# Attention's value products turned round: values with 64 ones columns as weights, exponentials streamed, output transposed

## What was changed

The values of a 128-key tile, beside 64 columns of ones, are now the 128x128 weights, and up to 288 columns of exponentials stream past them: 8 products a head in place of 15. The output has the head's 64 dimensions on one half of the partitions, and on the other half 64 copies of the row sums, with queries along the free axis. ScalarE copies the sums to the partitions of the values (`take_den`), VectorE takes the reciprocal there and multiplies straight into `xT`. The transposes of x, their copies and the two rounds at the end that held only them go. The ones in the value tile are set later in VectorE's list.

```diff
-VW = DH + 2
+VW = 2 * DH
...
-        o_ps = ps6[:, 0:QT * VW].rearrange("p (t d) -> p t d", d=VW)
-        maxT_ps, xT_ps = ps7, ps7
+        o_ps = banks[:, 3072:4096].rearrange("p (a n) -> p a n", a=2)[:, :, 0:HALF]
+        maxT_ps = ps7[:, 512 - P:512]
...
+        def own(h):
+            return slice(h % 2 * DH, h % 2 * DH + DH)
+        def rest(h):
+            return own(h + 1)
...
-            def take_xT(r):
...
-                act.wait_ge(s_xT, r - 1)
-                act.activation(xT[:, at:at + n, pair % 4:pair % 4 + 1], xT_ps[:, 0:n, None], ACT.Copy)\
-                   .then_inc(s_xT_sb, 1)
+            def take_den(h):
+                act.wait_ge(s_o, h + 1)
+                act.wait_ge(s_shift, min(h + 3, HEADS))
+                wait(act, s_xT_sb, h)
+                act.activation(den[own(h), :, :], o_ps[rest(h), :, :], ACT.Copy, bias=1e-9).then_inc(s_den, 1)
...
-            for r in range(-1, HEADS + 2):
+            for r in range(-1, HEADS):
                 if r + 3 < HEADS:
                     round_k(r + 3)
                     round_q(r + 3)
                 if r + 1 < HEADS:
                     for g in range(3):
                         exp(r + 1, g)
-                if r >= 2:
-                    take_xT(r)
+                if 0 <= r < HEADS:
+                    take_den(r)
                 if r + 3 < HEADS:
                     round_q_again(r + 3)
...
             def norm(h):
-                dve.wait_ge(s_o, h + 1)
-                dve.tensor_scalar_add(den[:, :], o_ps[:, :, DH], 1e-9).then_inc(s_den, 1)
                 dve.wait_ge(s_den, h + 1)
-                dve.reciprocal(inv[:, :], den[:, :]).then_inc(s_inv, 1)
+                dve.reciprocal(den[own(h), :, :], den[own(h), :, :]).then_inc(s_inv, 1)
                 dve.wait_ge(s_inv, h + 1)
-                at = h % 2 * DH
-                dve.tensor_tensor(x_nat[:, h // 2 % 2, :, at:at + DH], o_ps[:, :, 0:DH],
-                                  inv[:, :, None].to_broadcast([P, QT, DH]), ALU.mult).then_inc(s_o_sb, 1)
+                at = h // HPB * SEQ
+                dve.tensor_tensor(xT[own(h), at:at + SEQ, h % HPB // 2].rearrange("p (a n) -> p a n", a=2),
+                                  o_ps[own(h), :, :], den[own(h), :, :], ALU.mult).then_inc(s_xT_sb, 1)
...
-            def weigh(h, i):
-                q = item_q[i]
-                for t in range(i + 1):
-                    at = PT_AT[t] + (i - t) * P
-                    last = mm(o_ps[0:q, i, :], probsT[:, h % 2, at:at + q], v_sb[:, h % SLOTS, t, :],
-                              start=t == 0, stop=t == i)
...
-            def transpose_x(r):
...
+            def weigh(h, a, t):
+                q0, end = max(t * P, a * HALF), a * HALF + HALF
+                at = PT_AT[t] + q0 - t * P
+                return mm(o_ps[:, a, q0 - a * HALF:HALF], v_sb[:, h % SLOTS, t, :], probsT[:, h % 2, at:at + end - q0],
+                          start=t == 0, stop=t == (2, QT - 1)[a])
...
-                wait(pe, s_o_sb, min(r, HEADS))
-                if r >= 2:
-                    transpose_x(r)
+                wait(pe, s_xT_sb, min(r, HEADS))
                 if c:
-                    for i in range(3):
-                        weigh(r, i)
+                    for t in range(QT):
+                        weigh(r, 1, t)
                 if a:
                     transpose_max(r + 2)
                 if c:
-                    for i in range(3, QT):
-                        weigh(r, i)
+                    for t in range(3):
+                        last = weigh(r, 0, t)
+                    last.then_inc(s_o, 1)
```

More of the change, by code:

```diff
@@ L131, in build @@
             v_sb = sb("v_sb", [P, SLOTS, QT, VW], FP32, tmp)
-            x_nat = sb("x_nat", [P, 2, QT, P], FP32, tmp)
             neg_max = sb("neg_max", [P, 2, QT], FP32, tmp)
             max_cols = sb("max_cols", [P, 2, K_COL], FP32, tmp)
-            inv = sb("inv", [P, QT], FP32, tmp)
-            den = sb("den", [P, QT], FP32, tmp)
         with ExitStack() as tmp:
@@ L195, in build @@
         hT_hi = sb("hT_hi", [P, EFF], FP32R)
+        den = h_sb[:, 0:SEQ].rearrange("p (a n) -> p a n", a=2)
         with ExitStack() as tmp:
@@ L241, in build @@
         s_inv = sem("s_inv")
-        s_o_sb = sem("s_o_sb")
-        s_xT = sem("s_xT")
+        s_v_ones = sem("s_v_ones")
         s_xT_sb = sem("s_xT_sb")
@@ L327, in load_v @@
             def load_v(h, s):
-                sp.dma_start(v_sb[:, s, 0:4, 0:DH],
+                sp.dma_start(v_sb[:, s, 0:4, own(s)],
                              v[h:h + 1, 0:4 * P, :].rearrange("a (t p) d -> p (a t) d", p=P)).then_inc(s_v[s], 16)
-                sp.dma_start(v_sb[0:SEQ - 4 * P, s, 4, 0:DH],
+                sp.dma_start(v_sb[0:SEQ - 4 * P, s, 4, own(s)],
                              v[h:h + 1, 4 * P:SEQ, :].rearrange("a s d -> (a s) d")).then_inc(s_v[s], 16)
@@ L339, in _ @@
             load_qk(1, 1)
-            sp.wait_ge(s_zero, 9)
+            sp.wait_ge(s_v_ones, 3)
             for h in range(SLOTS - 1):
@@ L357, in _ @@
                 if h == 3:
+                    sp.wait_ge(s_zero, 7)
                     sp.dma_start(out[TOK:TOK + P, :], zeros[:, 0:DM]).then_inc(s_yzero, 16)
-                if h < ZEROED:
-                    at = (YT - h) * P
+                if 3 <= h < ZEROED + 3:
+                    at = (YT + 3 - h) * P
                     sp.dma_start(y_packed[at:at + P, :], zeros[:, 0:DM]).then_inc(s_yzero, 16)
@@ L473, in _ @@
             low_parts(1)
-            pool.wait_ge(s_zero, 9)
+            pool.wait_ge(s_zero, 7)
             for h in range(2, HEADS):
@@ L494, in _ @@
                 if c == 10:
-                    pool.wait_ge(s_xT_sb, 2 * PAIRS)
+                    pool.wait_ge(s_xT_sb, HEADS)
                 split_chunk(1, c)
@@ L577, in exp @@
                     act.activation(probsT[:, h % 2, at:at + 512], colT_ps[g], ACT.Exp, scale=0.125).then_inc(s_exp, 1)
-            def take_xT(r):
-                part, pair = r % 2, (r - 2) // 2
-                at = pair // 4 * SEQ + (0, 4 * P)[part]
-                n = (4 * P, SEQ - 4 * P)[part]
-                act.wait_ge(s_xT, r - 1)
-                act.activation(xT[:, at:at + n, pair % 4:pair % 4 + 1], xT_ps[:, 0:n, None], ACT.Copy)\
-                   .then_inc(s_xT_sb, 1)
+            def take_den(h):
[3 more added lines that the diff above has]
+                act.activation(den[own(h), :, :], o_ps[rest(h), :, :], ACT.Copy, bias=1e-9).then_inc(s_den, 1)
             act.preload_act_table_set("natural_log_exp_and_others")
@@ L654, in _ @@
             group(0, False)
+            act.wait_ge(s_xT_sb, HEADS)
             with act.Fori(1, GROUPS) as g:
@@ L747, in _ @@
             dve.memset(k_two[0:DH, :, SEQ:].bitcast(FP32), 0.0).then_inc(s_zero, 1)
-            dve.memset(v_sb[:, :, :, :], 1.0).then_inc(s_zero, 1)
-            dve.wait_ge(s_zero, 7)
-            dve.memset(v_sb[SEQ - 4 * P:P, :, 4, 0:DH], 0.0).then_inc(s_zero, 1)
             dve.memset(zeros[:, :], 0.0).then_inc(s_zero, 1)
@@ L785, in norm @@
             def norm(h):
-                dve.wait_ge(s_o, h + 1)
-                dve.tensor_scalar_add(den[:, :], o_ps[:, :, DH], 1e-9).then_inc(s_den, 1)
                 dve.wait_ge(s_den, h + 1)
-                dve.reciprocal(inv[:, :], den[:, :]).then_inc(s_inv, 1)
+                dve.reciprocal(den[own(h), :, :], den[own(h), :, :]).then_inc(s_inv, 1)
                 dve.wait_ge(s_inv, h + 1)
-                at = h % 2 * DH
-                dve.tensor_tensor(x_nat[:, h // 2 % 2, :, at:at + DH], o_ps[:, :, 0:DH],
-                                  inv[:, :, None].to_broadcast([P, QT, DH]), ALU.mult).then_inc(s_o_sb, 1)
+                at = h // HPB * SEQ
+                dve.tensor_tensor(xT[own(h), at:at + SEQ, h % HPB // 2].rearrange("p (a n) -> p a n", a=2),
+                                  o_ps[own(h), :, :], den[own(h), :, :], ALU.mult).then_inc(s_xT_sb, 1)
+            dve.memset(v_sb[:, :, :, :], 1.0).then_inc(s_v_ones, 1)
+            dve.wait_ge(s_v_ones, 1)
+            for n in range(2):
+                dve.memset(v_sb[SEQ - 4 * P:P, n::2, 4, own(n)], 0.0).then_inc(s_v_ones, 1)
             dve.wait_ge(s_aux_sb, 4)
@@ L928, in _ @@
             group(0, False)
+            dve.wait_ge(s_xT_sb, HEADS)
             with dve.Fori(1, GROUPS) as g:
@@ L1089, in transpose_max @@
                 pe.wait_ge(s_max_cols, h + 1)
-                wait(pe, s_xT_sb, h - 3)
                 pe.transpose(maxT_ps[0:K_COL, 0:P], max_cols[:, h % 2, :], ident[:, :]).then_inc(s_maxT, 1)
@@ L1114, in weigh_ready @@
                 pe.wait_ge(s_exp, 3 * h + 3)
-            def weigh(h, i):
-                q = item_q[i]
-                for t in range(i + 1):
-                    at = PT_AT[t] + (i - t) * P
-                    last = mm(o_ps[0:q, i, :], probsT[:, h % 2, at:at + q], v_sb[:, h % SLOTS, t, :],
-                              start=t == 0, stop=t == i)
```

(11 more changed lines are left out.)

## What the kernel has to compute

```python
# attention: q, k, v are (4, 8, 576, 64); position i sees j where i // 64 >= j // 64
scores = scale * np.matmul(q, k.transpose(0, 1, 3, 2))
scores = np.where(mask, scores, -1000000000.0)
scores = scores - np.max(scores, axis=-1, keepdims=True)
attn = np.exp(scores)
attn = attn / (np.sum(attn, axis=-1, keepdims=True) + 1e-09)
x = np.matmul(attn, v)              # then to (2304, 512)
# a dense layer: x @ w_in (512 x 2048), softplus, @ w_out (2048 x 512)
# then 8 experts, two for each token: relu(x @ w1[e]) @ w2[e], weighted and summed
```

## Where the time went without the edit

| what | value |
|---|---|
| median of 3 runs | 1272.39 us (1272.14 to 1272.61) |
| profiled execution, its own time | 1270.73 us |
| span of its trace | 1268.6 us |
| TensorE busy, mean granted clock | 1181.6 us (93%), 0.97 |
| VectorE busy | 503.5 us (40%) |
| ScalarE busy | 450.9 us (36%) |
| chain that ended last | TensorE 89% |

### Its profile

The page is one execution under the profiler, slowest core; times in us unless marked ns, Lnnn a source line. Parts: engine busy times, 40 slices in busy tenths (PEclk is TensorE's granted clock), DMA queues, the critical chain, the costliest instruction groups (busy, mean ns, idle before and its releaser), DMA issues.

```text
span 1268.6 us, 21334 instructions
## 1 busy us (share of the span) xinstructions
PE 1181.6 (93%) x6587; PEld 1039.0 (82%) x6588; DVE 503.5 (40%) x1102; ACT 450.9 (36%) x820; POOL 494.1 (39%) x494
## 2 busy tenths in 40 slices
PE   5999999999999999999997289999999999999990
PEld 5999999889989999898986178888888888888870
DVE  6666666563444444544475331111111111112620
ACT  4555555433434353443432022222222222222220
POOL 7445555390010010101288379189993000006412
PEclk9999999999999999999998599999999999999995
DMA  6555444310010010101143454167411111116853
GB/s 156 164 163 146 124 129 111 122 56 1 1 51 1 8 42 0 50 0 50 52 148 115 134 166 177 41 223 258 173 49 41 41 41 41 50 41 209 281 138 53
DMA packets 84656, 122.05 MB, mean 96 GB/s; under 512 B 33408, under 2 KB 33408, under 8 KB 84608
## 3 DMA queue, kind: packets, MB, share of 16 engines
q1 hardware_dynamic: 65200, 78.09, 19.8%
q0 software_dynamic: 7168, 21.05, 5.8%
q10 hardware_dynamic: 12240, 22.30, 5.5%
HBM read 87.68 MB, written 33.72 MB: 96 GB/s over the span
## 4 chain that ended last, share of the span: by engine, by line
PE 89%; DMA 4%; DVE 3%; issue 1%; POOL 1%; ACT 1%; ACTq 0%; DVEq 0%; SPq 0%; POOLq 0%
PE ps L1120 7%; PE ps L1271 6%; PE ps L1273 6%; PE ps L1272 6%; PE ps L1297 5%; PE ps L1295 5%; PE ps L1296 5%; PE ps L1178 5%; PE ps L1180 5%; PE ps L1179 5%; PE ps L1194 5%; PE ps L1195 5%; PE ps L1193 5%; PE ps L1084 3%; DMA out<-y_back,late_tok 3%; PE ps L1281 3%
## 5 line engine op out<-in xcount | busy, mean ns | idle before, releaser
L469 POOL TENSOR_TENSOR W<-raw,W 128x512 fp32r<-128x512 f32 x160 | 207.5, 1297 | 13.3
L999 DVE TENSOR_TENSOR hT_lo<-ps,hT_hi 128x512 fp32r<-128x512 f32 x82 | 52.8, 686 | 280.2 <-ACT hT_hi L682 280.2
L487 POOL DMA_INDIRECT x_sorted<-x,rows_of x36 | 36.2, 1007 | 291.3 <-DVE rows_of L888 279.6
L467 POOL TENSOR_SCALAR W<-raw 128x512 fp32r<-128x512 f32 x160 | 102.9, 643 | 104.8 <-DMA raw<-w_all 103.5
L1271 PE MATMUL ps<-W,xs_hi 128*128 x328 | 132.8, 405 | 3.3 <-DVE xs_lo L993 3.3
L1178 PE MATMUL ps<-x_hi,W 128*128 128x384 f32 x384 | 133.1, 347 | 3.1 <-DVE g_sb L824 3.1
L824 DVE SCALAR_TENSOR_TENSOR g_sb<-ps,h_abs 128x384 f32<-128x384 f32 x96 | 53.6, 558 | 196.0 <-ACT h_abs L624 194.3
L620 ACT ACTIVATE h_abs<-ps 128x384 f32<-128x384 f32 x96 | 47.2, 492 | 234.0 <-PE ps L1180 222.1
L1295 PE MATMUL ps<-W,hT_hi 128*128 x328 | 128.4, 392 | 2.1 <-DVE hT_lo L999 2.1
L1180 PE MATMUL ps<-x_hi,W 128*128 128x384 f32 x384 | 130.4, 339 | 0.0
L1179 PE MATMUL ps<-x_lo,W 128*128 128x384 f32 x384 | 130.0, 339 | 0.0
(11 more groups left out here) (185 smaller groups left out, 2297.1 us busy)
## 6 DMA issues: line engine op xcount, KB each, us to landing
raw<-w_all SPq DMA_DIRECT2D x80, 512.0 KB, 6.3
xs<-x_sorted ACTq DMA_DIRECT2D x41, 256.0 KB, 2.7
y_packed<-y_sb ACTq DMA_DIRECT2D x40, 256.0 KB, 2.0
q_raw<-qT SPq DMA_DIRECT2D x64, 144.0 KB, 3.0
k_raw<-kT SPq DMA_DIRECT2D x64, 144.0 KB, 3.0
out<-y_high SPq DMA_DIRECT2D x18, 256.0 KB, 4.6
y_packed<-zeros SPq DMA_DIRECT2D x17, 256.0 KB, 3.0
v_sb<-v SPq DMA_DIRECT2D x32, 128.0 KB, 2.2
```

Source lines behind the costliest of these rows:

```text
L469: pool.tensor_tensor(W[:, buf, 1, at], raw[buf][c // 2][:, c % 2, :], hi.bitcast(FP32), ALU.subtract).then_inc(s_w, 1)
```

## Forecast, written ahead of the run

VectorE's lengthened chain was to bound attention: 4.8 us more gap less 0.5 saved, 133 us over 31 heads, plus about 10 at the end, gives 1415; 15 for the clock makes 1430 us, range 1385 to 1480.

## Timing with the edit

Slower: a run takes 18.8% more time than it did.

The changed kernel takes 1512.19 us (median of 4 runs) against 1272.5 us (the kernel before, median of 4 with one more run): a ratio of 1.188, 95% interval 1.186 to 1.190. It is slower, as forecast, but by 240 us where 158 were forecast and 208 was the end of the range. The profiled execution has a span of 1511.4 us.

A forecast was written before the change was run, and what follows sets the result against it.

The forecast's parts named there:

- The chain: VectorE chain from value products to the 384-column score product: gap grows from 1.67 to 6.5 us, 4.8 more.
- TensorE's saving: TensorE in attention: 0.3 us a head of transposes, value products from 3.3 to 2.9 to 3.1; 0.5 netted.
- The road to a faster kernel: Attention: reciprocal at 1 ns a number, value products only 1.8 us; time near 1262 us, chance of faster 0.03.
- Its stall "of about 1.5": In the faster case, TensorE would save 1.8 us a head against a stall of about 1.5.
- ScalarE's order: ScalarE's last rounding, behind the sums, holds the next round's first score product about 1.4 us, inside the same gap.
- the term for the clock: TensorE in attention: gaps over 3 us may cost its clock every round, 0 to 50 us; 15 added.
- the 1415: Whole kernel: time in us after 133 over 31 heads and about 10 more, before 15 for the clock.
- The ceiling of 50: TensorE in attention: upper end, 50 us in all, of the loss from a lowered clock after gaps.
- The 10 us: End of attention: the last two heads and the wait before the dense layer add about 10 us.

## Looking back

### Why the prediction was right in kind and wrong in size

**The main cause.** The slowdown comes from the reciprocal, which the change widens from 5 to 576 numbers per partition. It takes 3.75 us a head in a chain (value products, copy of the sums, reciprocal, multiply, first row maximum, next score product) that TensorE had just covered before. Added alone to the kernel before, it gave 1509.14 us, where the whole change gives 1512.19, though with less gap and more lost clock. With a multiply by a constant in its place the changed kernel took 1321.32 us.

The shares are best read where the dense layer starts, since a kernel that does not divide by the sums sends other tokens to the experts behind it: at 256.6 us before, 492.7 after, 400.7 with TensorE's gaps filled with work that nothing waits for, 307.4 with the multiply by a constant. So of the 236 us, 92 are the clock that the gap costs, 93 the longer gap that the reciprocal makes, and 51 are left. Of these some 30 are the other links of the chain: with a 0.65 us copy, and a multiply grown from 0.49 to 1.2 us, the gap is still 3.17 us a head against 1.66, 1.5 more, less 0.5 that TensorE saves, over 29 rounds. Some 9 are the start: in each kernel with the whole change the first full round starts at 34.3 to 34.8 us in place of 25.0, because the loads wait for the ones that VectorE now writes later. No run puts the ones back alone; with the reciprocal alone added to the kernel before, that round starts at 24.2. The last 12 or so, where the granted clock was 0.95 in the mean, were not taken apart.

**The chain was right.** The prediction added up a gap of 6.5 us between the value products and the third score product; 6.42 was measured. That it comes so close is partly luck, since it holds two errors that cancel. The reciprocal, drawn from two rows of 3 and 5 numbers (176 and 191 ns), was set at 4.2 us and took 3.75: from 5 to 576 numbers it grows by 6.2 ns a number, not 7. The multiply was set at 0.75 us and takes 1.17.

The Trainium skill, "VectorE: DVE Perf Modes", in its walkthrough of the 8-slice pipeline, says that a reciprocal is an iterative divide with a repeat count of 8. Read as eight cycles of the 0.96 GHz that the page gives, that is an estimate of 4.8 us for 576 numbers. It takes less in the trace, 3.75 us, and the measurement decides.

**TensorE's saving was right.** 0.5 us a head was reckoned; with the clock held up, the removed transposes gave 0.4 (from score product to value products 2.03 us in place of 2.41) and the turned products 0.1 (3.17 in place of 3.27). The road to a faster kernel that the prediction named, a reciprocal at 1 ns a number and value products of 1.8 us, failed at both. Its stall "of about 1.5" was also added up loosely: its own terms give 1.2.

**ScalarE's order was read rightly.** The prediction placed its 1.4 us of delay inside the same gap; with the rounding put ahead of the copy again the time was 1511.45 us, unchanged.

**The step that failed is the term for the clock.** The prediction said that gaps of over 3 us "may do this every round, 0 to 50 us in all; I add 15". They do it every round, for 91 us: 1421.18 us without the loss is close to the 1415 that the other terms gave. The ceiling of 50 was the error. After a gap the grant was at half through the scores and into the value products, so a head has 3.69 us of scores in place of 2.04 and 4.69 us of value products in place of 3.33: 3.0 us a head, 93 us over 31 heads. A ceiling could have been worked out: the scores and value products that follow a gap take 2.41 and 3.27 us in the trace of before, 5.2 after the saving; at half rate throughout they would take at most 5.2 us more, 161 us over 31 heads, not 50.

The Trainium skill, "TensorE: Matmul & The Clock Gate", Part 1, says that a clock gate follows how busy the array is and has two levels, 1.2 and 2.4 GHz. The windows agree: 0.50 and 1.00, with values between only where a window spans a change.

**A term left out.** The late start of attention was put at nothing, though the change names the ones that are set later. It cost 9.6 us. The 10 us put down for the last heads and the wait before the dense layer were 12, and near 5 with the clock held up; so that the 1415 fits so well is in part luck too.

### What to carry to other kernels

Putting an output into the layout that the next step wants can move a per-row scalar into a full tile: count what each operation on it costs per number, above all a reciprocal, which here cost 3.75 us where a multiply by a constant of the same tile cost 0.46. When a setting-up operation is moved back in an engine's list, look for the loads that wait for it and for what stands behind these: here it cost 9.6 us at the start. When a change opens a recurring gap in TensorE's work, price the work that follows the gap at half clock, in each round, as the upper bound of the loss, and give it real weight: the two kernels here lost 3.0 and 4.3 us a head under bounds of 5.2 and 5.7. To tell a lost clock from a long wait, fill the gap with work that nothing waits for: what comes back is the clock.

### What the runs showed of the hardware that was not expected

- Less idle time did not mean more clock. With the reciprocal alone added to the kernel before, TensorE idles once a head, 2.04 us in the head shown, yet the clock stood at 0.50 from 60 to 200 us; in the changed kernel it idles twice, 1.37 and 2.87 us, and the clock returned to 1.00 in each of the rounds looked at, for 0.72 in the mean from 100 to 200 us. Why the one recovers and the other doesn't was not tried.
- With a multiply by a constant in the reciprocal's place, and a gap of 3.17 us of which TensorE idles about 1.4, the clock mostly held: 0.96 from 100 to 200 us, with nothing filled in.
- The multiply out of PSUM on 64 partitions by 576 numbers, written to every fourth word, took 1.17 us, 2 ns a number; before, 320 numbers on 128 partitions took 0.49, 1.5 ns a number with its fixed cost. Whether the stride or the operands make the difference was not tried.
